# Twenty-six dummy turns, an earlier first expert, and GpSimd for its first low parts

## The diff under test

In the routing, 26 dummy turns in place of 16 stand ahead of the one-hot products. Expert 0's `w1` is loaded once the logits of the third batch are done (that half of the place no longer holds anything that is read), its `w2` once those of the last batch are, ahead of the last store of `x2`; SyncE no longer waits for that store to land before it loads expert 1. The four low pieces of expert 0's `w1` are computed by GpSimd, ahead of the first gather, and no longer by VectorE at the end of the routing; VectorE waits for them before it goes on to those of `w2`.

```diff
--- before.py
+++ after.py
@@ -422,6 +422,14 @@
 
             eng.sem_inc(waited, 1)
 
+        def load_w1(sp, e):
+            sp.dma_start(w_low[:, e % LOWS, 0:KT * FE].bitcast(F32).rearrange("p (k n) -> p k n", k=KT),
+                         w1[e].rearrange("(k p) n -> p k n", p=P)).then_inc(expert_in[e % LOWS], 16)
+
+        def load_w2(sp, e):
+            sp.dma_start(w_low[:, e % LOWS, KT * FE:WPE].bitcast(F32).rearrange("p (k n) -> p k n", k=FT),
+                         w2[e].rearrange("(k p) n -> p k n", p=P)).then_inc(expert_in[e % LOWS], 16)
+
         CONSTS = 6 + 9
         MIX, PROJ, VEE, YOU = 0, 2 * KT, 4 * KT, 4 * KT + ST
         GROUPS = YOU + 2 * KT
@@ -1085,8 +1093,13 @@
                 sp.dma_start(x2_dram[bass.ds(b * S + FULL * P, LAST), :], x2[0:LAST, FULL, :]).then_inc(x2_stored, 16)
 
             sp.sem_inc(x2_stored, 16 * FROM)
-            with sp.Fori(0, B) as b:
+            with sp.Fori(0, B - 1) as b:
                 store_x2(b)
+            sp.wait_ge(logits_mm, 2 * (B - 1))
+            load_w1(sp, 0)
+            sp.wait_ge(logits_mm, 2 * B)
+            load_w2(sp, 0)
+            store_x2(B - 1)
 
         def high_x2(b, m, cols):
 
@@ -1570,7 +1583,6 @@
             mark("names_done")
             step(nc.vector.tensor_copy(slots[:, :, 1], obank[:, 1, NSLOT:2 * NSLOT]))
             mark("slots_done")
-            low_parts(dve, (0, 0, 1), "w1")
 
         @block.scalar
         def _(act):
@@ -1617,7 +1629,7 @@
             nc.tensor.matmul(obank[0:1, 0, STEERS * NSLOT:STEERS * NSLOT + E], ntile[:, :], to_upto[:, 0, :],
                              start=True, stop=True).then_inc(steered, 1)
 
-            keep_busy(obank[:, 1, P:2 * P], 16)
+            keep_busy(obank[:, 1, P:2 * P], 26)
             for n in range(ST):
                 pe.wait_ge(routed, marks[f"rows_done{n}"])
                 for f in range(n * B, (n + 1) * B):
@@ -1632,21 +1644,16 @@
         @block.sync
         def _(sp):
 
-            sp.wait_ge(x2_stored, 16 * (FROM + 2 * B))
             sp.wait_ge(logits_turned, B)
 
             def load(e):
-                place = w_low[:, e % LOWS, :].bitcast(F32)
-                sp.dma_start(place[:, 0:KT * FE].rearrange("p (k n) -> p k n", k=KT),
-                             w1[e].rearrange("(k p) n -> p k n", p=P)).then_inc(expert_in[e % LOWS], 16)
-                sp.dma_start(place[:, KT * FE:WPE].rearrange("p (k n) -> p k n", k=FT),
-                             w2[e].rearrange("(k p) n -> p k n", p=P)).then_inc(expert_in[e % LOWS], 16)
+                load_w1(sp, e)
+                load_w2(sp, e)
 
             def relay(e):
                 sp.wait_ge(expert_in[e % LOWS], 32 * (e // LOWS + 1))
                 sp.sem_inc(experts_ready, 1)
 
-            load(0)
             load(1)
             relay(0)
             relay(1)
@@ -1671,6 +1678,10 @@
         def _(pool):
             pool.wait_ge(x2_stored, 16 * (FROM + 2 * B))
             pool.wait_ge(zero_stored, 16)
+            for i in halves_of["w1"]:
+                pool.wait_ge(whigh_done, i + 1)
+                w = piece(w_low, 0, i)
+                nc.gpsimd.tensor_tensor(w, w.bitcast(F32), piece(w_high, 1, i).bitcast(F32), ALU.subtract).then_inc(wlow_done, 1)
             pool.wait_ge(routed, marks["names_done"])
 
             def gather(t, u):
@@ -1870,6 +1881,7 @@
 
             dve.sem_inc(y_out, FROM)
             x_low(0)
+            dve.wait_ge(wlow_done, PIECES // 2)
             low_parts(dve, (0, 0, 1), "w2")
             relu(0)
             x_low(1)
```

## What the kernel has to compute

```python
logits = np.einsum('bsd,de->bse', x, w_gate)
local_gate = 1.0 / (1.0 + np.exp(-np.einsum('bsd,de->bse', x, w_local).squeeze(-1)))
for b in range(B):
    prev_e = -1
    for s in range(S):
        fresh_e = int(np.argmax(logits[b, s]))
        if s == 0 or local_gate[b, s] < 0.5:
            e = fresh_e
        else:
            e = prev_e if prev_e >= 0 else fresh_e
        prev_e = e
        ls = logits[b, s] - logits[b, s].max()
        p = np.exp(ls)
        p /= p.sum() + 1e-09
        h = np.maximum(x[b, s] @ w1[e], 0.0)
        out[b, s] = p[e] * (h @ w2[e])
```

## Where the time went without the edit

| what | value |
|---|---|
| median of 3 runs | 784.36 us (783.81 to 786.03) |
| the profiled execution | 782.21 us, span 780.5 us |
| PE, DVE, ACT, POOL busy | 739.0, 473.8, 357.6, 204.1 us |
| granted TensorE clock, mean | 0.983 |
| chain that ended last, by engine | PE 89%, DVE 4%, DMA 2%, SPq 2% |
| one low piece, DVE L1394, 128x1024 | 1221 ns |
| one high piece, ACT L1768, 128x1024 | 1052 ns |
| one cast of 64x576 on POOL, L590 | 665 ns |

### Its profile

The page is one execution under the profiler, slowest core; times in us unless marked ns, Lnnn a source line. Parts: engine busy times, 40 slices in busy tenths (PEclk is TensorE's granted clock), DMA queues, the critical chain, the costliest instruction groups (busy, mean ns, idle before and its releaser), DMA issues.

```text
span 780.5 us, 15636 instructions
## 1 busy us (share of the span) xinstructions
PE 739.0 (95%) x4955; PEld 641.8 (82%) x4956; DVE 473.8 (61%) x1058; ACT 357.6 (46%) x783; POOL 204.1 (26%) x377
## 2 busy tenths in 40 slices
PE   4699999999999999999999978999999999999993
PEld 3598888888889989989989968788888888888772
DVE  7689999988547536536535575846555564545221
ACT  2478778777534235235235224543425334252120
POOL 4268888755710000000000002021121212112122
PEclk9999999999999999999999986999999999999997
DMA  7733334332000001001001068544535444311110
GB/s 166 230 77 88 72 81 95 68 79 67 17 16 1 2 0 62 0 0 60 0 0 61 1 224 323 214 145 149 188 118 209 153 177 164 120 43 41 33 45 20
DMA packets 80925, 70.44 MB, mean 90 GB/s; under 512 B 61352, under 2 KB 61352, under 8 KB 80842
## 3 DMA queue, kind: packets, MB, share of 16 engines
q1 hardware_dynamic: 76874, 58.52, 24.3%
q0 software_dynamic: 4000, 11.28, 4.2%
HBM read 59.72 MB, written 11.90 MB: 92 GB/s over the span
## 4 chain that ended last, share of the span: by engine, by line
PE 89%; DVE 4%; DMA 2%; SPq 2%; issue 1%; ACT 1%; POOL 0%; POOLq 0%; DVEq 0%; ACTq 0%
PE sbank L455 25%; PE sbank L1907 11%; PE sbank L1909 11%; PE sbank L1908 11%; PE tbank L885 5%; PE sbank L914 3%; PE sbank L915 3%; PE obank L958 3%; PE obank L885 3%; PE sbank L445 2%; PE obank L964 2%; PE tbank L1892 1%; PE tbank L1932 1%; PE obank L1932 1%; PE obank L1624 1%
## 5 line engine op out<-in xcount | busy, mean ns | idle before, releaser
L1699 POOL DMA_INDIRECT out_dram<-y,sid x22 | 22.3, 1012 | 211.3 <-DVE y L1868 211.3
L1907 PE MATMUL sbank<-w_high,xsT_h 128*128 x184 | 74.7, 406 | 2.2 <-DVE xsT_l L1828 1.7
L1394 DVE TENSOR_TENSOR w_low<-w_low,w_high (+1 forms) x64 | 74.0, 1221 | 0.4 <-ACT w_high L1768 0.3
L1690 POOL DMA_INDIRECT xs<-x_dram,slots x3 | 4.2, 1387 | 262.7 <-DVE slots L1571 257.8
L689 ACT ACTIVATE probs<-sbank,nmax 128x128 f32<-128x128 f32 (+3 forms) x128 | 67.5, 534 | 11.1 <-DVE nmax L791 10.6
L1909 PE MATMUL sbank<-w_low,xsT_h 128*128 x184 | 72.1, 392 | 0.0
L1908 PE MATMUL sbank<-w_high,xsT_l 128*128 x184 | 72.0, 391 | 0.0
L1907 PE MATMUL sbank<-w_high,hidT_h 128*128 x176 | 71.0, 404 | 0.2
L1768 ACT CAST w_high<-w_low (+1 forms) x64 | 62.3, 1052 | 16.7 <-SPq L1647 16.7
L914 PE MATMUL sbank<-k,q 128*128 128x256 f32 (+1 forms) x192 | 69.0, 371 | 0.8 <-ACT probs L689 0.8
L1909 PE MATMUL sbank<-w_low,hidT_h 128*128 x176 | 68.9, 392 | 0.0
(11 more groups left out here) (278 smaller groups left out, 1988.7 us busy)
## 6 DMA issues: line engine op xcount, KB each, us to landing
w_low<-in_moe_w_dram SPq DMA_DIRECT2D x16, 2048.0 KB, 13.9
k_raw<-in_k_dram SPq DMA_DIRECT2D x32, 128.0 KB, 2.6
q_raw<-in_q_dram SPq DMA_DIRECT2D x32, 128.0 KB, 2.6
v_raw<-in_v_dram SPq DMA_DIRECT2D x32, 128.0 KB, 2.4
x_dram<-x SPq DMA_DIRECT2D x4, 1024.0 KB, 4.4
win_raw<-in_moe_w_in_dram SPq DMA_DIRECT2D x1, 2048.0 KB, 8.1
wsg_raw<-in_moe_w_sg_dram SPq DMA_DIRECT2D x1, 1152.0 KB, 6.0
wout_raw<-in_moe_w_out_dram SPq DMA_DIRECT2D x1, 1024.0 KB, 10.6
```

The source lines that it names most:

```text
L1394: nc.vector.tensor_sub(w, w.bitcast(F32), piece(w_high, high_place, i).bitcast(F32)).then_inc(wlow_done, 1)
L1907: nc.tensor.matmul(dst, xh, wh, start=first, stop=False)
```

## Timing with the edit

Change in run time: +0.64%.

The changed kernel takes 790.33 us (median of 6 runs, 788.43 to 790.63) beside 785.88 us before (6 runs): a ratio of 1.0064, 95% interval 1.005 to 1.0078. It is slower by 4.5 us between the medians and by 5.0 by the ratio. A gain of 5.4 us had been forecast.

A forecast was written before the change was run, and what follows sets the result against it. Between 451 and 484 us the routing's chain was taken to bound the kernel: VectorE steps, one-hot products, slots, first gather. Gains of 3.7 and 2.9 us made 6.6 if all held, likeliest 5.4, giving 779.0 us, range 775.8 to 783.0.

The forecast's parts named there:

- gains nothing by itself: Routing: VectorE's low pieces ended ahead of the gather, off the path, so giving them to GpSimd gains 0 us by itself.
- the sum: Routing to first tile: 3.7 us from quicker products plus 2.9 from the gather, 6.6 us if all holds; likeliest 5.4.
- the rival that GpSimd's subtractions slow VectorE's chain to twice its time: Routing from about 460 us: turns end before row_hot, clock stays low, about 787 us; chance of slower 0.09.
- The term for the turns: Before the one-hot products: ten more turns raise the clock, products take about 4.5 us, ending near 472.3; 3.7 us gained.
- The term for the load: First gather: expert 0 loaded earlier, expert 1 landed by about 470, so the gather takes 2.9 us less than 6.56.

## Looking back

### Why the prediction was wrong

**The main cause.** GpSimd's four subtractions were put beside the routing's chain of small VectorE steps, and hold it: a held step ends only when GpSimd's running instruction does. In the changed kernel four of these steps take 1.64, 2.28, 2.20 and 2.46 us and not 0.18, 0.18, 0.18 and 0.67, each until a GpSimd instruction of 2.36 us is over. The part of the chain between `pos` (the tokens' places) and the first row_hot (the operand that the one-hot products wait for) grows from 3.42 to 10.79 us. With these subtractions back on VectorE, and all else of the change kept, the kernel took 776.94 us beside 790.33 for the whole change; the kernel before took 784.63 and 785.88 beside them. With four such subtractions over unused data put into the kernel before, and no other change, the same four steps took 1.61, 1.81, 1.75 and 2.01 us, and the kernel took 787.93 us beside 784.63.

**How the loss grows from 7.4 to 13.4 us.** Between the profiles of the changed kernel and of the one with VectorE's low parts, the first expert product lies 14.7 us apart (494.17 and 479.48). 1.6 us are there before the routing begins, and profiles of kernels that are alike up to there differ by as much. 7.4 are the holds. 4.2 are the one-hot products, which took 8.77 us at 1.2 GHz and not 4.57 at almost full clock: TensorE had nothing to do for 8.6 us ahead of them, and the clock fell. (Their start lies 0.3 us nearer to row_hot, which completes the sum.) 1.8 more lie behind the products, where the 44 dummy turns, two thirds of the time at the low clock, took 7.30 us. So the hold on VectorE also threw away what the ten turns had bought.

**The step that failed** is the statement that giving the low parts to GpSimd "gains nothing by itself", taken as if it cost nothing either. VectorE's low parts were off the path, which was right. But the sum has no term for what GpSimd's instructions do to VectorE. That stands only in the rival that GpSimd's subtractions slow VectorE's chain to twice its time, with 787 us and a chance of 0.09. This rival was the one that came, but mis-sized: the held part of the chain took 3.2 times its time (10.79 for 3.42 us), since it is not VectorE at half speed but a wait of a short step for the end of a long instruction, and a step of 0.18 us then takes up to 2.3 us. The clock came out otherwise too: it was high under the 26 turns and fell in the 8.6 idle us behind them. With the same subtractions cut into instructions of 128x128 the holds shrank to 0.1 to 0.2 us and the kernel took 785.07 us beside 784.63 for the kernel before.

The Trainium skill, page "SBUF — State Buffer", section "Who interferes with whom", states this as an exclusive lock on a port pair that the two engines share, held for a whole instruction: by a VectorE copy, cast or tensor_scalar in a two-port mode, and against GpSimd's reads also by a VectorE instruction with two inputs in SBUF. The traces agree: tensor_scalar (pos_i, 1.64 us), cast (tile_of, 2.20) and the tensor_tensor of two SBUF tensors (tile_hot, 2.46) were held, the reduction and the product that read PSUM (0.33 us each) were not. One tensor_scalar and one cast more (row_i and row_of, 0.16 us each) got through, both just where one GpSimd instruction ended and the next began. What no run here tells is which port it is.

**The term for the turns was right in size, and its mechanism was seen in two of the four profiles with 26 turns.** It was said that ten more turns bring the clock back before the one-hot products, which then take 4.5 us. In the kernel with turns and load, and VectorE's low parts, the clock fell at 463.9 and was back at 467.3, under the 26 turns, as forecast, and the products took 4.57 us; with the whole change and GpSimd's subtractions cut small it fell at 462.5 and was back at 465.9, and they took 4.67. With the turns alone they took 5.01 us, but there the clock had not fallen under the turns; it held until 472.4, when it fell under the last of the products. That its products were quick is in part luck of the execution. In the changed kernel the clock had not fallen under the turns either. The kernel with the turns alone took 782.17 us, 2.5 under the median of the kernel before, with an interval that reaches from 0.2 to 3.4 us. (The forecast has the turns end at 467.6; its own terms, 465.7 and 2.1, give 467.8, and the products' end at 472.3 rests on that.)

**The term for the load was right too.** The first gather was to take 2.9 us less once expert 1 had landed. It took 3.88 us and not 6.56 in the kernel with turns and load, where the loads were over by 472 and the gather started at 473.24. That kernel is 5.2 us faster than the one with the turns alone, more than the 2.9 of the gather. Two things had not been counted. With the late load, ScalarE's casts of expert 0 ended only at 481.63 and would have held the first tile even with a quicker gather. And the clock fell once more after the idle stretch ahead of the first tile: from the first expert product to the end the profiled execution took 296.9 us with the turns alone, and 294.1 with the early load as well, where the clock stayed up. In the changed kernel itself the load had landed by 473 us as well, and the gather was off the path, but the time went into the dummy turns, most of it at the low clock.

**The sum.** 6.6 us were forecast if the turns and the load worked, and without GpSimd's part 7.7 were measured between the medians and 6.4 by the ratio; in the profiles the way from `pos` to the first tile is 6.6 us shorter (14.3 and not 20.9). The forecast was wrong by the one part that it had left without a price.

### What to carry to other kernels

Before work is moved to GpSimd, look at what VectorE does in the same stretch: a chain of small dependent steps is the worst neighbour, since each step can wait for a whole GpSimd instruction, and its price is the length of that instruction, not the number of elements. If it has to lie there, cut it into short instructions, and count what that adds to GpSimd itself: here 9.32 became 17.05 us, half of it by the cut and half because GpSimd now waited for VectorE, and the gather waited behind it. An idle engine and work off the path do not make a move free, and a delay ahead of TensorE can cost twice, by itself and by the clock that falls meanwhile.

### What the runs showed that was not expected

- A second VectorE step issued right behind a held one got through: row_i (0.16 us) started at 468.36, after tile_i had taken 2.28 us, with GpSimd's next subtraction starting at 468.37.
- One GpSimd subtraction of 128x1024 took 2.36 us on two tensors (in place over one of them) beside a median of 1.89 with one tensor for both inputs; one of 128x128 took 0.45 us, and 0.90 to 0.98 us in the stretch where VectorE's steps read two tensors in SBUF. So the hold is mutual; in that stretch VectorE's steps were longer by 0.14 us each from the second of entries on.
- The same code meets the fall of the clock at different points. With 26 turns it fell at 463.9 and came back at 467.3 in the kernel with the early load, and fell only at 472.4 in the one with the turns alone, where TensorE's instructions up to there are the same. In the kernel with turns and load, the slowest two of six runs (780.6 and 780.8 us) had a mean granted clock of 0.978 and 0.984, and the fastest (775.5) 0.992. The Trainium skill, page "TensorE: Matmul & The Clock Gate", in the section "What's actually happening", calls the behaviour of the gate run-variable for one and the same kernel, which these six runs agree with.
